# Sum and inverse two steps from the end of selection, counts a round sooner, expert pieces in turn, first rows turned sooner

### Which function is being tuned?

```python
def _attn_ref(q, k, v):                       # 4 x 8 heads, 576 x 64
    scores = scale * np.matmul(q, k.transpose(0, 1, 3, 2))
    kth = np.partition(scores, -top_k, axis=-1)[..., -top_k:-top_k + 1]      # top_k = 32
    scores = np.where(scores >= kth, scores, -1000000000.0)
    attn = np.exp(scores - np.max(scores, axis=-1, keepdims=True))
    attn = attn / (np.sum(attn, axis=-1, keepdims=True) + 1e-09)
    return np.matmul(attn, v)

def _moe_ref(x, w1, w2, w3, w_out):           # x 2304 x 512, w 512 x 768
    h = np.maximum(np.maximum(x @ w1, x @ w2), x @ w3)
    return h @ w_out

def _moe2_ref(x, modality_id, w_gate, modality_bias, w1, w2):   # 8 experts, 512 x 1024 x 512
    logits = x @ w_gate + modality_bias[modality_id]
    e_idx = np.argmax(logits, axis=1)
    probs = softmax(logits)
    gate_w = probs[np.arange(N), e_idx]
    for e in range(E):
        mask = e_idx == e
        h = np.maximum(x[mask] @ w1[e], 0.0)
        out[mask] = gate_w[mask, None] * (h @ w2[e])
```

### What does the change do?

The three sums of a round's exponentials are asked for behind the sixth instead of the fifth step of selection, and the inverse one step later too. In the last eight rounds of the maxout layer three groups move one round up, and the count of the early tokens runs one round sooner; the fetch of the first expert keeps its place (LOAD_AT). SyncE asks for a piece of an expert when the piece before it has landed. Of the first chunk, rows are turned behind X1, T1 and T2 instead of T1, T2 and L2. Of the second chunk, the last rows are turned in the middle of the last output products of the first.

```diff
--- before.py
+++ after.py
@@ -57,7 +57,7 @@
 WORK = {"Q": 1.2, "H": 0.8, "V": 1.8, "A": 2.7, "X": 5.3, "Y": 3.5, "T": 0.5, "L": 0.9, "W": 5.3}
 SOFTMAX_AT = (0.0, 0.0, 0.08, 0.16, 0.3, 0.42, 0.54)
 RECTIFY_AT = 0.7
-INVERSE_AT = 4
+INVERSE_AT = 5
 TOP_BUFS = 3
 CHAIN_STEPS = CHAIN * GROUP + SMALL_CHAIN * FOLDED
 
@@ -89,7 +89,8 @@
 PIECES = 4
 PIECE = 2 * D * F2 // P // PIECES
 H_BANKS = 3
-FIRST_TURNS = ((), (0, 1), (2,))
+FIRST_TURNS = ((), (0, 1), ())
+FIRST_MIDDLE = 2
 COUNT_LATE_AT = 2
 RUN_LATE_AT = 1
 
@@ -113,8 +114,8 @@
          [(0, ("T", 0)), (0, A[10]), (0, ("L", 0)), (0, A[11])]]
 LAST_PARTS = PARTS[:1] + [
     [(1, ("X", 1)), (1, ("Y", 2)), (0, A[2])],
-    [(1, ("X", 2)), (1, ("T", 1)), (0, A[3]), (1, ("L", 1))],
-    [(1, ("T", 2)), (0, A[4]), (1, ("L", 2)), (0, A[5])],
+    [(1, ("X", 2)), (1, ("T", 1)), (0, A[3]), (1, ("L", 1)), (1, ("T", 2)), (0, A[4]), (1, ("L", 2))],
+    [(0, A[5])],
     [(0, A[6]), (0, A[7])],
     [(0, ("Y", 0)), (0, ("X", 0)), (0, A[8]), (0, ("T", 0)), (0, A[9]), (0, ("L", 0)), (0, A[10]), (0, A[11])],
     [(0, ("Y", 1)), (0, ("Y", 2)), (0, ("X", 1)), (0, ("X", 2))],
@@ -142,9 +143,10 @@
 PLACE = {g: k for k, g in enumerate(ORDER)}
 assert len(PLACE) == len(ORDER) == DK + SUPERS * (len(A_GROUPS) + 3 * XT)
 
-COUNT_AT = LAST_START + RPB
-RECTIFY_LAST, TURN_LAST = COUNT_AT + 2, COUNT_AT + 3
-assert RECTIFY_LAST + 1 == TURN_LAST == LAST_ROUND - 1 and COUNT_AT >= ROUNDS + LAG
+COUNT_AT = LAST_START + RPB - 1
+LOAD_AT = COUNT_AT + 1
+RECTIFY_LAST, TURN_LAST = LOAD_AT + 2, LOAD_AT + 3
+assert RECTIFY_LAST + 1 == TURN_LAST == LAST_ROUND - 1 and LOAD_AT >= ROUNDS + LAG
 
 
 def in_range(r):
@@ -157,7 +159,7 @@
     return [(m, g[1]) for m, g in maxout_groups(r) if g[0] == "A" and g[2] == WAYS - 1]
 
 
-LAST_UNITS = [unit for r in range(COUNT_AT, RECTIFY_LAST) for unit in finished_units(r)]
+LAST_UNITS = [unit for r in range(LOAD_AT, RECTIFY_LAST) for unit in finished_units(r)]
 
 
 def round_items(r):
@@ -173,7 +175,7 @@
     return [item for item in items if item is not None]
 
 
-TURN_AT = {("T", 1): (0,), ("T", 2): (1,), ("L", 2): (2,)}
+TURN_AT = {("X", 1): (0,), ("T", 1): (1,), ("T", 2): (2,)}
 
 
 def work_done(items):
@@ -624,12 +626,16 @@
             sp.dma_start(mod64[:, :], modality.rearrange("(t p) -> p t", p=P),
                          allow_slow_non_contiguous=True).then_inc(ids_in, 16)
 
-            def load_expert(e):
+            def load_expert(e, landed):
+
 
                 w1e = e_w1[bass.ds(e, 1), :, :].rearrange("a (c p) n -> p (a c) n", p=P)
                 w2e = e_w2[bass.ds(e, 1), :, :].rearrange("a (c p) n -> p (a c) n", p=P)
                 for n in range(PIECES):
                     src = w1e[:, 2 * n:2 * n + 2, :] if n < 2 else w2e[:, 4 * (n - 2):4 * (n - 2) + 4, :]
+                    if n > 0:
+
+                        wait_apart(sp, passed2, raw_in[n - 1], landed)
                     sp.dma_start(raw_piece(n), src).then_inc(raw_in[n], 16)
 
             for r in range(LAST_ROUND):
@@ -646,11 +652,11 @@
                 elif r == 1:
                     load_weights(w3_sb, w_in[WAYS], w3_in_sem)
                     load_weights(wg_sb[:, :, :], w_gate, w3_in_sem)
-                elif r == COUNT_AT:
+                elif r == LOAD_AT:
 
                     sp.wait_ge(pv_done, ROUNDS)
                     sp.wait_ge(star_ready, 1)
-                    load_expert(sp.value_load(shared.star_i[0:1, 0:1], min_val=0, max_val=E - 1))
+                    load_expert(sp.value_load(shared.star_i[0:1, 0:1], min_val=0, max_val=E - 1), 16)
 
             sp.wait_ge(ids_in, 16)
             sp.wait_ge(routing_in, 16 * 2)
@@ -662,7 +668,7 @@
             with sp.Fori(0, n_used) as a:
 
                 wait_apart(sp, passed2, low_ready, a * PIECES + PIECES)
-                load_expert(sp.value_load(act_i[0:1, 0, bass.ds(a + 1, 1)], min_val=0, max_val=E - 1))
+                load_expert(sp.value_load(act_i[0:1, 0, bass.ds(a + 1, 1)], min_val=0, max_val=E - 1), a * 16 + 32)
             for n in range(PIECES):
                 wait_apart(sp, passed2, raw_in[n], n_used * 16 + 16)
 
@@ -771,7 +777,7 @@
                 nc.gpsimd.tensor_tensor(hT[:, m % 2, first:first + 2, half * BLK:(half + 1) * BLK], both[0], both[1],
                                         ALU.add).then_inc(ways_added, 1)
 
-            for r in range(-AHEAD, COUNT_AT + 1):
+            for r in range(-AHEAD, LOAD_AT + 1):
                 if in_range(r - 1):
                     leave_out(r - 1)
                 for m, u in finished_units(r - 1):
@@ -954,7 +960,7 @@
                 steps, at = [], []
                 if in_range(r - 1):
                     steps, at = softmax_steps(r - 1), list(SOFTMAX_AT)
-                for m, u in finished_units(r - 1) if r <= COUNT_AT else LAST_UNITS if r == RECTIFY_LAST else []:
+                for m, u in finished_units(r - 1) if r <= LOAD_AT else LAST_UNITS if r == RECTIFY_LAST else []:
                     at.append(RECTIFY_AT if in_range(r - 1) else 0.0)
                     steps.append(lambda m=m, u=u: rectify(m, u))
                 if r == RECTIFY_LAST:
@@ -975,7 +981,7 @@
                         copy_out(r - LAG - 1)
                     elif item[2][0] != "Y":
                         copy_moe(*item[1:])
-                        if r == TURN_LAST and item[2] in TURN_AT:
+                        if r >= RECTIFY_LAST and item[2] in TURN_AT:
                             for n in TURN_AT[item[2]]:
                                 x_high_part(0, n)
                 for step in steps[ran:]:
@@ -1022,6 +1028,8 @@
                 if f == RUN_LATE_AT:
                     gate_exp(nc, act, shared, late_part, late)
             for n in range(SUBS):
+                if n == FIRST_MIDDLE:
+                    x_high_part(1, SUBS - 1)
                 out_rows(0, n)
                 for m in FIRST_TURNS[n]:
                     x_high_part(1, m)
@@ -1220,8 +1228,7 @@
 
             link(nc.vector.tensor_scalar(rows_f[:, :], rows_f[:, :], float(E * CAP - CH), None, ALU.min))
             nc.vector.tensor_copy(rows_i[:, :], rows_f[:, :]).then_inc(tables_ready, 1)
-            for n in range(SUBS):
-                x_low_part(1, FIRST_TURNS[n])
+            x_low_part(1, range(SUBS))
 
             dve.wait_ge(tables_ready, 1)
             n_used = dve.value_load(totals_i[0:1, 0:1], min_val=1, max_val=E)
@@ -1383,11 +1390,14 @@
                                                stop=(k == DK - 1 and i == 2))
                 ins.then_inc(h_ready, 1)
 
-            def out_products(g, n):
+            def out_products(g, n, middle=()):
                 if n >= 2:
 
                     pe.wait_ge(y_copied, g * SUBS + n - 1)
                 for f in range(FB2):
+                    if f == FB2 // 2:
+                        for m in middle:
+                            turn_x(g + 1, m)
                     if n == 0 and f in (0, FB2 - 2):
 
                         pe.wait_ge(h_low, g * FB2 + (FB2 - 2 if f == 0 else FB2))
@@ -1400,13 +1410,13 @@
             for r in range(AHEAD):
                 for i in range(GROUP):
                     score_tile(r, i)
-            for r in range(TURN_LAST):
+            for r in range(RECTIFY_LAST):
                 one_round(r)
                 if r == COUNT_AT:
 
                     pe.wait_ge(scores_copied, ROUNDS * GROUP)
                     count_tokens(nc, pe, shared, early_part, early, s_ps[:, 0, :])
-            for item in round_items(TURN_LAST):
+            for item in round_items(RECTIFY_LAST) + round_items(TURN_LAST):
                 moe_group(*item[1:])
                 for n in TURN_AT[item[2]] if item[2] in TURN_AT else ():
                     turn_x(0, n)
@@ -1423,7 +1433,7 @@
                     count_tokens(nc, pe, shared, late_part, late, count_ps)
             wait_apart(pe, passed2, low_ready, PIECES)
             for n in range(SUBS):
-                out_products(0, n)
+                out_products(0, n, (SUBS - 1,) if n == FIRST_MIDDLE else ())
                 for m in FIRST_TURNS[n]:
                     turn_x(1, m)
```

### What did one profiled run look like?

The page is one execution under the profiler, slowest core; times in us unless marked ns, Lnnn a source line. Parts: engine busy times, 40 slices in busy tenths (PEclk is TensorE's granted clock), DMA queues, the critical chain, the costliest instruction groups (busy, mean ns, idle before and its releaser), DMA issues.

```text
span 998.4 us, 17982 instructions
## 1 busy us (share of the span) xinstructions
PE 920.6 (92%) x5324; PEld 678.8 (68%) x5325; DVE 716.1 (72%) x2191; ACT 570.9 (57%) x1226; POOL 652.8 (65%) x622
## 2 busy tenths in 40 slices
PE   4588879999999999999999999999989999989995
PEld 1244657677676667676676677675864988988994
DVE  4999999998999999999999999995114521331120
ACT  2577778777777677777776776775314121332211
POOL 7899988987887887888787977865151312221221
PEclk9999989999999999999999999999999999999998
DMA  5721212112112221212121122101072151142110
GB/s 200 241 56 50 62 33 60 60 53 59 52 56 67 55 57 51 68 44 67 51 57 55 47 61 67 39 25 40 8 160 73 33 200 64 42 156 96 42 53 32
DMA packets 60696, 69.69 MB, mean 70 GB/s; under 512 B 8065, under 2 KB 41985, under 8 KB 60609
## 3 DMA queue, kind: packets, MB, share of 16 engines
q1 hardware_dynamic: 56688, 58.40, 19.8%
q0 software_dynamic: 3920, 10.27, 3.2%
HBM read 59.05 MB, written 9.60 MB: 69 GB/s over the span
## 4 chain that ended last, share of the span: by engine, by line
PE 68%; issue 11%; ACT 10%; DVE 6%; POOL 2%; ACTq 0%; DVEq 0%; POOLq 0%
PE m_ps L1321 13%; PE m_ps L1395 10%; PE m_ps L1342 9%; PE s_ps L1381 7%; PE s_ps L1266 6%; PE m_ps L1335 6%; PE t_ps L1278 6%; PE o_ps L1294 4%; DVE top L1080 4%; ACT probs L878 2%; PE o_ps L1381 2%; ACT below L870 2%; PE m_ps L1349 1%; ACT probsT L907 1%; DVE upper L1082 1%
## 5 line engine op out<-in xcount | busy, mean ns | idle before, releaser
L740 POOL TENSOR_TENSOR scores<-scores,below 128x576 f32<-128x576 f32 x144 | 199.6, 1414 | 96.4 <-ACT below L870 96.4
L1321 PE MATMUL m_ps<-xT,w_sb 128*128 128x192 f32 x1152 | 200.5, 329 | 3.6 <-issue 3.5
L1321 PEld LDWEIGHTS m_ps<-xT,w_sb 128*128 128x128 f32 x1152 | 187.0, 191 | 5.4 <-issue 5.4
L1080 DVE MAX8 top<-upper 128x8 f32<-128x288 f32 x384 | 156.2, 448 | 14.2 <-POOL lower L695 13.9
L1082 DVE MATCH_REPLACE8 upper<-top,upper 128x288 f32<-128x288 f32 x288 | 126.0, 443 | 0.0
L1278 PEld LDWEIGHTS t_ps<-ident,probs 128*128 128x128 f32 x720 | 81.2, 143 | 62.4 <-issue 58.8
L1278 PE MATMUL t_ps<-ident,probs 128*128 128x128 f32 x720 | 109.2, 283 | 12.0 <-ACT probsT L907 11.6
L878 ACT ACTIVATE probs<-scores,shift 128x576 f32<-128x576 f32 x144 | 112.3, 788 | 11.6 <-issue 7.7
L1266 PE MATMUL s_ps<-k_sb,q_sb 64*64 64x288 f32 (+1 forms) x576 | 101.7, 460 | 15.3 <-ACT fall L895 5.9
L907 ACT COPY probsT<-t_ps 128x640 f32<-128x640 f32 x192 | 103.0, 563 | 16.9 <-PE t_ps L1278 15.1
L748 POOL TENSOR_SCALAR probs<-probs,inverse 128x576 f32<-128x576 f32 x144 | 105.4, 755 | 8.0 <-DVE inverse L1063 8.0
(11 more groups left out here) (202 smaller groups left out, 1700.8 us busy)
## 6 DMA issues: line engine op xcount, KB each, us to landing
k_sb<-keys_t SPq DMA_DIRECT2D x48, 288.0 KB, 3.0
v_sb<-values SPq DMA_DIRECT2D x48, 256.0 KB, 2.7
raw<-e_w SPq DMA_DIRECT2D x12, 1024.0 KB, 14.1
q_sb<-queries_t SPq DMA_DIRECT2D x48, 96.0 KB, 1.9
maxout_rows<-x_rows SPq DMA_DIRECT2D x18, 256.0 KB, 2.0
w_sb<-w SPq DMA_DIRECT2D x2, 1536.0 KB, 11.2
v_sb<-values SPq DMA_DIRECT2D x48, 32.0 KB, 2.6
stage<-w_t SPq DMA_DIRECT2D x1, 1536.0 KB, 8.0
```

Of the source, the lines that this page charges most:

```text
L740: nc.gpsimd.tensor_tensor(scores[:, r % RING, i, :], scores[:, r % RING, i, :], below[:, i, :], ALU.subtract).then_inc(masked_ready, 1)
L1080: nc.vector.max(best, src).then_inc(topk_step, 1)
L1321: ins = nc.tensor.matmul(dst[:, a * BLK:(a + 1) * BLK], w_sb[:, w, c, (first + a) * P:(first + a + 1) * P], xT[:, m % 2, c, b % SPAN * BLK ...
```

### How fast was the old version?

| | |
|---|---|
| median of 3 runs (lowest to highest) | 999.74 us (999.37 to 1004.85) |
| profiled execution, its own time | 1000.0 us |
| its span | 998.4 us |
| PE busy | 920.6 us (92%) |
| DVE busy | 716.1 us (72%) |
| POOL busy | 652.8 us (65%) |
| ACT busy | 570.9 us (57%) |
| selection ends (last sum on DVE) | 696.4 us |
| chain, eight matmuls of L1335 from 721.88 us | 3.44 us |
| chain, last matmul of L1342 ends, first of L1381 begins | 766.34 and 772.79 us |
| granted clock and DMA share, 739 to 747 us | 1.00 and 0.84 |
| granted clock and DMA share, 747 to 756 us | 0.81 and 0.51 |

### What happened to the run time?

The edit saved 0.61% of the run time.

| | before | after |
|---|---|---|
| median of 7 runs (lowest to highest) | 999.82 us (998.85 to 1004.85) | 994.61 us (993.46 to 996.01) |
| span of the profiled execution | 998.4 us | 993.0 us |
| PE busy | 920.6 us | 920.3 us |

The ratio after to before is 0.9939, with a 95% interval of 0.992 to 0.9959. TensorE does the same work; 5.4 us of the span are gone.

A forecast was written before the change was run, and what follows sets the result against it. The prediction took TensorE to set the end where the change acts. Its terms, 1.5 + 3.5 + 1.4 + 1.5 = 7.9 us saved, gave 992.0 us, with a range of 986 to 998.5 us.

The forecast's parts named there:

- Selection: Selection rounds: with the sum asked for one step later, 1.5 us of TensorE's waits come back.
- nothing behind the inverse would be late: Selection: the inverse moves by about 0.4 us, but GpSimd takes it up only later, so nothing is delayed.
- The counts a round sooner: Last maxout rounds: counts come about 7 us sooner, counted toward the 3.5 us, with no cost named.
- The stop between the A groups: After selection, up to 747.62 us: issue pieces of 3.9 us and slow matmuls of 1.95 us; 3.5 us come back.
- The first rows: Last X matmul to first expert matmul, 6.4 us: rows turned under the X groups give 1.4 us.
- The second chunk: Gap of 1.54 us before the second chunk: hidden by turning its third rows amid the products, 1.5 us.
- The loops behind it: Later chunks: order kept and pieces asked for long before use; no gain counted.
- The other side: Earlier load meets the count round's instructions, stall grows, first weights come late: 1002 us; chance of slower 0.05.

### Why was the prediction right in the time and wrong about the stop?

**The time.** 992.0 us was forecast, with a range of 986 to 998.5 us, and 994.61 us was measured; the spans differ by 5.4 us where 7.9 us were expected. (The median on record then, 999.74 us, less 7.9 us is 991.8 us; the forecast rounds up.) No one part carries the gain. Four of about equal size do: 1.5 us in the first rounds of selection, 1.5 us between the group Y0 (eight matmuls of xT by w3o_sb) and the group X1 behind the last hidden groups, 1.4 us from X1 to the first expert matmul, 1.5 us ahead of the second chunk; 0.5 us are given back by the new place of the counts. The two turnings are the largest cause together, 2.8 us of 5.4 us. By themselves, with the counts in their old place, they took the kernel from 1001.35 to 998.90 us.

**Selection, 1.5 us expected.** The size was right by luck: the place was wrong. The prediction expected TensorE's waits for ScalarE's copy of the scores to shrink over the rounds. They did, from 20.6 to 15.7 us, but in the steady rounds, behind 90 us, what TensorE no longer waited there (1.9 us) it waited for the copied probabilities instead (1.6 us), and over forty copies of o_ps the two traces keep one distance. The gain comes from the start, where VectorE sets the pace and the sum had stopped it 1.02 and 1.41 us in the first two rounds. With the later step alone the third copy of o_ps came at 84.75 us instead of 86.47 us and all later ones but the fifth (0.6 us) were as far ahead. That nothing behind the inverse would be late held for the pace and not for GpSimd: between 90 and 650 us it waited for the inverse in three rounds, 3.1 us in all, where before it never did.

**The counts a round sooner, no cost foreseen.** They cost 0.5 us: the values' product that stood behind an A group, one of the hidden groups (2.70 us of matmuls, during which ScalarE copied the probabilities), now stands behind the short matmuls of the counts, and TensorE waits 0.45 us for that copy.

**The stop between the A groups, 3.5 us expected.** This is the step that failed. The prediction read the 3.9 us of "issue", and the slow matmuls behind them, as TensorE's instructions coming late behind the expert's megabytes and the list's writes, and expected earlier counts and pieces asked for in turn to give 3.5 us of the 5.8 us back. 1.47 us came back. With the expert asked for only after the A groups, the stop was there as before: ScalarE's copies came 3.9 and 6.3 us behind their matmuls. With GpSimd's fifteen list writes held back, it was gone: 20.3 us from Y0 to the end of the last A group, against 25.8 us in the changed kernel, and copies 0.03 or 0.04 us behind their matmuls. So the list writes were the half of the reason that held. That it is instructions that come late is not shown: with the expert late no packet of an instruction queue moved between 720 and 746 us, and the stop was there. The change does not remove them and starts them only about 8 us sooner (at 718.01 instead of 726.34 us). Up to X1 the stretch takes 27.2 us without them, so that the stop and the slow matmuls behind it cost 6.9 us before and still 5.5 us after.

Where the 1.47 us come from is not shown. With the pieces at once the stretch from Y0 to X1 took 35.75 us, with the pieces in turn 32.67 us, before 34.14 us. But two kernels that run the same instructions here as the kernel before, the one with only the sum later and the one with only the turnings, took 35.03 and 33.82 us, and the one with no piece beside the A groups took 35.2 us. One trace each, with a spread of 1.2 us where nothing differs, can't say whether the order of the pieces or chance gave the 1.47 us. The kernel with the pieces at once ran in 996.87 us, a ratio of 0.9958 to the kernel before on its chip; the whole change has 0.9939, and the intervals overlap.

**The slow matmuls behind the stop.** The granted clock is 0.81 of 2.4 GHz from 747 to 756 us before, and 0.77 from 739.6 to 746.6 us after, so part of each stretch ran at 1.2 GHz; TensorE had stood still ahead of it in both, for 3.9 and for 2.9 us. The loss is the same kind, at an earlier place: 6.87 us for thirty-two matmuls that took 5.40 us before the stop. In four of the other kernels the clock was lower still: 0.84 from 736 to 758 us, against 0.92 in these two.

**The first rows, 1.4 us.** Right: 1.36 us. But it hangs on the earlier counts. With the turnings alone TensorE waited 1.72 us for the gathered rows behind X1.

**The second chunk, 1.5 us.** Right: 1.48 us, with the 1.54 us gap gone. The loops behind it did not move (0.05 us), as was said.

**The other side.** That the earlier load would meet the count round and lengthen the stop was named as the way to 1002 us. The kernel with the counts sooner and the pieces at once has a stretch 1.6 us longer than the kernel before, and 0.7 us longer than the one with only the sum later. That is too near the spread to call it shown, and the other parts outweighed it: 996.87 us against 1001.35 us.

### What carries over to other kernels?

A wait that an engine has in every round is worth only what it costs where that engine sets the pace; compare the distance between two traces round by round before counting the wait as many times as it appears. A gain of 1 to 2 us in one stretch of one trace needs a second trace of the same instructions beside it: here three of them differed by 1.2 us. A gap that is called issue, or whose releaser is not known, needs a test by taking one neighbour at a time away: here the megabytes and the small writes were both suspected, and only without the small writes was the stop gone. And an early use of gathered rows is worth its time only together with the early count that feeds the gather.

### What did the runs show of the hardware?

The signal by which TensorE tells that a group of matmuls is done, its semaphore mark, can come 4 to 9 us behind the end that the profile gives the matmuls. In the kernel before, the A group (hidden groups of the maxout layer) that ended at 736.11 us, by the pace of its matmuls, was told to ScalarE at 741.24 us, and the group of eight matmuls that ended at 736.90 us at 746.18 us. ScalarE in the timeline of the kernel before:

```profile
733.54 0.58 ACT L948 COPY x2T<-m_ps 128x512 f32<-128x512 f32 x1
741.26 0.49 ACT L935 ACTIVATE stage<-m_ps 128x384 f32<-128x384 f32 x1 [7.13 <-remote]
746.21 0.17 ACT L951 COPY logits<-m_ps 128x8 f32<-128x8 f32 x1 [4.46 <-remote]
```

The view names the releaser "remote", since it finds no instruction whose end fits the update; it was TensorE all the same. The ends of matmuls in the profile are modelled: the Trainium skill, page "Perfetto Trace Analysis", section "Tensor Engine Instruction (MATMUL, LD_WEIGHTS)", says that the end is estimated and that the mark is pushed only when PSUM has acknowledged all bytes. PSUM is the memory that matmuls write to. So the trace alone cannot tell whether the marks were held up or the last matmuls of the groups were. A part of the stop before is no late mark: inside one A group, where none of its sixteen matmuls waits for anything that was still to come, TensorE stood still as well, 0.14, 0.81 and 0.39 us. The chain of the kernel before:

```profile
741.89 2.05 PE m_ps L1321 x11
743.94 0.14 issue
...
744.67 0.81 issue
745.48 0.32 PE m_ps L1321
745.80 0.39 issue
746.19 0.58 PE m_ps L1321 x2
```

The granted clock was 1.00 there, and no packet of an instruction queue moved between 720 and 750 us. The two other kernels with the counts in their old place have such gaps too, those with the counts sooner have none; their cause is open. ScalarE's marks were on time in the same stretch: after the change its copy ended at 738.50 us, and TensorE, which waited for it, began at 738.64 us.

In the runs here marks were late only with the list writes on their way, and only from about 10 to 14 us after the first of them. The releaser called remote stands twice in the whole trace of each of the six kernels with the list in its place, always between 736 and 749 us, and never in the two with the list held back. The writes without the expert's pieces were enough. In the two kernels with the list held back the marks up to 753.24 us were on time, though the first write had been issued over 10 us earlier; the other engines had little left to do there. These are one trace for each kernel. How fifteen writes of this kind hold TensorE up stays open.

The list itself lands long after it is written: GpSimd waited 10.0 us before and 8.9 us after behind its last write, and 4.3 us with the expert held back. The Trainium skill, page "DMA: Bandwidth & Descriptors", section "Anatomy of one DMA — SWDGE (gpsimd) path", says that the update of the semaphore waits for the receipt of the last byte and that this can take surprisingly long where the target is HBM, as it is here. The waits of 8.9 to 10.0 us fit this, though the trace doesn't show the receipt itself; and the wait was less than half as long with none of the expert's pieces on their way.
